# Holding back one tile's output product into the two gaps of the last tile

**Trace summary.** The page is one execution under the profiler, slowest core; times in us unless marked ns, Lnnn a source line. Parts: engine busy times, 40 slices in busy tenths (PEclk is TensorE's granted clock), DMA queues, the critical chain, the costliest instruction groups (busy, mean ns, idle before and its releaser), DMA issues.

```text
span 630.2 us, 22791 instructions
## 1 busy us (share of the span) xinstructions
PE 594.1 (94%) x10470; PEld 575.7 (91%) x10470; DVE 398.8 (63%) x672; ACT 218.3 (35%) x407; POOL 40.0 (6%) x67
## 2 busy tenths in 40 slices
PE   3668899999999999999999999999999999999997
PEld 3667789999999899999999989999999989999997
DVE  5987797884784775586684785586583362542616
ACT  4336545245243134134234134125133331322313
POOL 0000000300300200200300200200300200000000
PEclk9999799999999999999999999999999999999999
DMA  8551644031031030012021020102000000000000
GB/s 244 166 160 37 208 133 139 20 86 44 14 86 57 2 110 17 16 41 76 28 83 35 28 85 27 33 7 81 29 3 27 2 26 1 1 1 27 2 26 25
DMA packets 13329, 35.19 MB, mean 56 GB/s; under 512 B 1585, under 2 KB 7985, under 8 KB 11889
## 3 DMA queue, kind: packets, MB, share of 16 engines
q1 hardware_dynamic: 9776, 29.01, 15.7%
q10 hardware_dynamic: 3456, 4.72, 2.1%
HBM read 29.01 MB, written 4.72 MB: 54 GB/s over the span
## 4 chain that ended last, share of the span: by engine, by line
PE 86%; DVE 5%; issue 4%; ACT 3%; DMA 2%; SPq 0%; DVEq 0%; ACTq 0%
PE ps L818 86%; DMA w<-in_w_dram 1%; DVE gate L783 1%; DMA rk_next<-in_rk_dram 1%; DVE rk L609 1%; ACT fk L480 1%; ACT x2s L456 0%; DVE rk_next L609 0%; ACT fk L456 0%; DVE us L741 0%; ACT gate L456 0%; DVE wp L609 0%; DVE gate L609 0%; DVE at_next L668 0%; ACT us L456 0%
## 5 line engine op out<-in xcount | busy, mean ns | idle before, releaser
L818 PE MATMUL ps<-us,ch 128*128 128x256 f32 x1296 | 165.8, 283 | 2.0 <-DVE us L741 1.6
L818 PE MATMUL ps<-hid,ch 128*128 128x256 f32 x1296 | 165.5, 282 | 0.5 <-issue 0.5
L818 PEld LDWEIGHTS ps<-us,ch 128*128 128x128 f32 x1296 | 157.3, 188 | 4.1 <-DVE us L741 2.2
L818 PEld LDWEIGHTS ps<-hid,ch 128*128 128x128 f32 x1296 | 157.3, 188 | 1.6 <-issue 0.6
L720 DVE SCALAR_TENSOR_TENSOR hid<-ps,hid 128x512 fp32r<-128x512 f32 x72 | 49.8, 691 | 152.7 <-ACT hid L552 152.4
L552 ACT ACTIVATE hid<-ps 128x512 fp32r<-128x512 f32 x72 | 42.8, 595 | 157.7 <-PE ps L818 157.6
L783 DVE SCALAR_TENSOR_TENSOR gate<-xf,cw,gate 128x256 f32<-128x256 f32 x144 | 62.3, 479 | 2.4 <-ACT gate L532 1.5
L818 PE MATMUL ps<-rk 48*64 48x32 f32 (+1 forms) x2240 | 47.4, 243 | 16.9 <-DVE rk L609 12.3
L818 PEld LDWEIGHTS ps<-rk 48*64 48x64 f32 (+1 forms) x2240 | 44.0, 162 | 20.3 <-issue 18.5
L609 DVE TENSOR_TENSOR rk<-rk,wp 112x1024 f32<-112x1024 f32 x35 | 43.3, 1236 | 9.9 <-PE ps L818 9.8
L818 PE MATMUL ps<-outw,x2s 128*128 128x384 f32 x216 | 40.7, 339 | 2.2 <-ACT x2s L456 1.8
(11 more groups left out here) (86 smaller groups left out, 615.5 us busy)
## 6 DMA issues: line engine op xcount, KB each, us to landing
rk<-in_rk_dram SPq DMA_DIRECT2D x7, 896.0 KB, 6.6
w<-in_w_dram SPq DMA_DIRECT2D x12, 448.0 KB, 3.7
vs<-in_v_dram SPq DMA_DIRECT2D x12, 384.0 KB, 6.5
out_dram<-gate ACTq DMA_DIRECT2D x24, 192.0 KB, 1.9
rk_next<-in_rk_dram SPq DMA_DIRECT2D x5, 896.0 KB, 6.3
gate<-in_moe_w_ch_dram SPq DMA_DIRECT2D x6, 384.0 KB, 3.5
xf<-in_moe_w_ch_dram SPq DMA_DIRECT2D x6, 384.0 KB, 3.2
gate<-in_moe_w_tok_dram SPq DMA_DIRECT2D x2, 384.0 KB, 7.8
```

The source lines that it names most:

```text
L818: return nc.tensor.matmul(out, lhsT, rhs, start=start, stop=stop, skip_group_check=True, **kw)
```

**Timings so far.**

- time, median of 3 runs: 630.97 us (630.54, 630.97, 633.69)
- span of the profiled execution: 630.2 us
- PE busy: 594.1 us (94%)
- DVE busy: 398.8 us (63%)
- ACT busy: 218.3 us (35%)
- chain that ended last: PE 86%, DVE 5%, issue 4%, ACT 3%, DMA 2%
- granted TensorE clock, 608 to 624 us: 1.00
- granted TensorE clock, 72 to 76 us: 0.50
- granted TensorE clock, 64 to 68 us: 1.00

**Reference program.**

```python
h2 = np.maximum(u @ w_ch1, 0.0) @ w_ch2        # channel mixer, 384 -> 1536 -> 384
x = u + h2
for k in range(K):                             # 5 taps
    gate_pre += conv_w[k][None, None, :] * xp[:, k:k + S, :]
gate = 1.0 / (1.0 + np.exp(-gate_pre))
val = x @ w_val
return gate * val @ w_out
```

**Modification.**

`O.1.0` is taken out from behind `C2.2.2` and is cut in two halves of 128 rows: `O.1.0` takes the place of the 12 matmuls `N.2.0`, and `O.1.1` stands before `O.2.0`, where the 14 matmuls `N.2.1` were. Each half takes one use of the ring. The last tile gets an `x2` and a gate of its own (`x2_last`, `gate_last`), in memory that the attention no longer uses, so that `x2s` and `gate` stay with the last but one tile until its halves are done. The waits of `X` on the tile before fall away in the last tile.

```diff
-    C2.2.2 O.1.0 C1.2.4 C2.2.3 C1.2.5 C2.2.4 C2.2.5 X.2.0 tap.2.0 N.2.0 V.2.0 tap.2.1 tap.2.2 gate.2.0 tap.2.3
-    M.2.0 tap.2.4 gate.2.1 S.2.0 M.2.1 S.2.1 N.2.1 O.2.0
+    C2.2.2 C1.2.4 C2.2.3 C1.2.5 C2.2.4 C2.2.5 X.2.0 tap.2.0 O.1.0 V.2.0 tap.2.1 tap.2.2 gate.2.0 tap.2.3
+    M.2.0 tap.2.4 gate.2.1 S.2.0 M.2.1 S.2.1 O.1.1 O.2.0
...
+LAST = (B - 1, TILES - 1)
+PARTED = (B - 1, TILES - 2)
+
+def halves_of_rows(b, j, g):
+
+    return (g,) if (b, j) == PARTED else (0, 1)
...
-        for _n in range(RING_BANKS.get(_s[0], 0)):
+        for _n in range(1 if _s[0] == "O" and (_b, _s[1]) == PARTED else RING_BANKS.get(_s[0], 0)):
             RING_USE[(_b, _s[0], _s[1], _s[2] + _n)] = len(RING_USE)
...
-KEEP = (12, 14)
...
+        with ExitStack() as of_the_last_tile:
+            x2_last = of_the_last_tile.enter_context(nc.sbuf_tensor("x2_last", [P, 2, DT, TT], F32R))
+            gate_last = of_the_last_tile.enter_context(nc.sbuf_tensor("gate_last", [P, DT * TT], F32))
...
                 elif kind == "X":
-                    if (b, j) != (0, 0):
+                    if (b, j) not in ((0, 0), LAST):
                         before = (b, "O", j - 1, 1) if j else (b - 1, "O", TILES - 1, 1)
                         need(act, mm_done, ring_filled(RING_USE[before]))
                     if (b, j) == LAST:
                         act.wait_ge(x2_done, since(b, 2 * TILES, 2 * j + 1))
-                        for sc in range(2):
-                            act.wait_ge(out_dma[sc], since(b, TILES, j, times=16))
...
                 elif kind == "O":
                     need(act, gv_lo, since(b, 2 * TILES, 2 * j + 2))
-                    for sc in range(2 - ((b, j) == LAST)):
+                    for sc in halves_of_rows(b, j, g)[:1 if (b, j) == LAST else 2]:
                         use = RING_USE[(b, "O", j, sc)]
                         need(act, mm_done, ring_filled(use))
-                        copy(rows_out[:, sc, :], ps[:, RING + use % 2, 0:DM]).then_inc(ring_free[use % 2], 1)
-                    for sc in range(2):
+                        copy(rows_of(b, j)[:, sc, :], ps[:, RING + use % 2, 0:DM]).then_inc(ring_free[use % 2], 1)
+                    for sc in halves_of_rows(b, j, g):
...
-                elif kind == "N":
-                    for n in range(KEEP[g]):
-                        mm(ps[:, PAIR_BANK[0], 0:TT], wcols("ch1", HI, 0), h1[:, HI, 0, 0:TT], n == 0, n == KEEP[g] - 1)
...
                 elif kind == "O":
-                    sums = [(ps[:, RING + (use + sc) % 2, 0:DM],
-                             lambda a, kt, sc=sc: x2s[:, a, kt, sc * P:(sc + 1) * P],
-                             lambda a, kt: wcols("out", a, kt * DM, DM), True) for sc in range(2)]
+                    halves = halves_of_rows(b, j, g)
+                    sums = {sc: (ps[:, RING + RING_USE[(b, "O", j, sc)] % 2, 0:DM],
+                                 lambda a, kt, sc=sc: x2_of(b, j)[:, a, kt, sc * P:(sc + 1) * P],
+                                 lambda a, kt: wcols("out", a, kt * DM, DM), True) for sc in halves}
                     for part, kts in ((0, range(2)), (1, range(2, DT))):
-                        for sc, (bank, *rows) in enumerate(sums):
-                            if part == 0 and sc == 1:
-                                use = RING_USE[(b, "O", j, 1)]
+                        for sc, (bank, *rows) in sums.items():
+                            if part == 0 and sc != g:
+                                use = RING_USE[(b, "O", j, sc)]
                                 need(pe, ring_free[use % 2], ring_read(use - 2))
-                            if sc == 0:
+                            if sc == g:
                                 need(pe, gv_hi, since(b, 2 * TILES, 2 * j + part + 1))
                             hi_terms(bank, kts, *rows, part == 0)
```

More of the change, by code:

```diff
@@ L187 @@
         INTO[(_n, _s)] = sum(copies(n, name) for n, name in INTO if landing(n) == landing(_n))
-KEEP = (12, 14)
-LAST = (B - 1, TILES - 1)
 TOK1_CHUNKS = 2
@@ L235, in build @@
         gate = sb("gate", [P, DT * TT])
-        gate3 = gate[:, :].rearrange("p (d t) -> p d t", d=DT)
-        rows_out = gate[:, :].rearrange("p (s n) -> p s n", s=2)
         cw = sb("cw", [P, DT, TAPS])
@@ L272, in build, with x2_of, gate_of, rows_of @@
         x2s = sb("x2s", [P, 2, DT, TT], F32R)
+        def x2_of(b, j):
+            return x2_last if (b, j) == LAST else x2s
+        def gate_of(b, j):
+            return (gate_last if (b, j) == LAST else gate)[:, :].rearrange("p (d t) -> p d t", d=DT)
+        def rows_of(b, j):
+            return (gate_last if (b, j) == LAST else gate)[:, :].rearrange("p (s n) -> p s n", s=2)
         wt["val"], wt["out"] = sb("val", [P, 2, DT * DM], F32R), sb("outw", [P, 2, DT * DM], F32R)
@@ L527, in att, with first_taps @@
                     copy(xs[:, HI, 2 * i:2 * i + 2, :], ps[:, bank:bank + 2, 0:DM]).then_inc(xh_done, 1)
-            def first_taps(dts):
+            def first_taps(b, j, dts):
                 for dt in range(dts.start, dts.stop):
-                    ins = nc.scalar.activation(gate3[:, dt, :], xf[:, dt, 0:TT], ACT.Copy, scale=cw[:, dt, 0:1])
+                    ins = nc.scalar.activation(gate_of(b, j)[:, dt, :], xf[:, dt, 0:TT], ACT.Copy, scale=cw[:, dt, 0:1])
                 return ins
@@ L559, in dense @@
                         act.wait_ge(x2_done, since(b, 2 * TILES, 2 * j + 1))
-                        for sc in range(2):
-                            act.wait_ge(out_dma[sc], since(b, TILES, j, times=16))
                         for dt in range(2):
-                            first_taps(slice(dt, dt + 1)).then_inc(tap0_done, 1)
+                            first_taps(b, j, slice(dt, dt + 1)).then_inc(tap0_done, 1)
                     for n, part in enumerate(PARTS):
                         need(act, x2_done, since(b, 2 * TILES, 2 * j + n + 1))
-                        copy(x2s[:, HI, part, :], xf[:, part, HALO:]).then_inc(x2_hi, 1)
+                        copy(x2_of(b, j)[:, HI, part, :], xf[:, part, HALO:]).then_inc(x2_hi, 1)
                     if (b, j) == LAST:
-                        first_taps(slice(2, DT)).then_inc(tap0_done, 1)
+                        first_taps(b, j, slice(2, DT)).then_inc(tap0_done, 1)
                 elif kind == "tap" and g == 0 and (b, j) != LAST:
@@ L574, in dense @@
                         need(act, out_dma[sc], since(b, TILES, j, times=16))
-                    first_taps(slice(0, DT)).then_inc(tap0_done, 1)
+                    first_taps(b, j, slice(0, DT)).then_inc(tap0_done, 1)
                 elif kind == "gate":
                     need(act, tap_done, since(b, DVE_TAPS * TILES, DVE_TAPS * j + (8, 12)[g]))
-                    nc.scalar.activation(gate3[:, PARTS[g], :], gate3[:, PARTS[g], :], ACT.Sigmoid)\
+                    part = gate_of(b, j)[:, PARTS[g], :]
+                    nc.scalar.activation(part, part, ACT.Sigmoid)\
                         .then_inc(gate_done, 1)
@@ L583, in dense @@
                     need(act, ring_free[use % 2], ring_read(use))
-                    copy(x2s[:, HI, PARTS[g], :], gate3[:, PARTS[g], :]).then_inc(gv_hi, 1)
+                    copy(x2_of(b, j)[:, HI, PARTS[g], :], gate_of(b, j)[:, PARTS[g], :]).then_inc(gv_hi, 1)
                 elif kind == "O":
                     need(act, gv_lo, since(b, 2 * TILES, 2 * j + 2))
-                    for sc in range(2 - ((b, j) == LAST)):
+                    for sc in halves_of_rows(b, j, g)[:1 if (b, j) == LAST else 2]:
                         use = RING_USE[(b, "O", j, sc)]
                         need(act, mm_done, ring_filled(use))
-                        copy(rows_out[:, sc, :], ps[:, RING + use % 2, 0:DM]).then_inc(ring_free[use % 2], 1)
-                    for sc in range(2):
+                        copy(rows_of(b, j)[:, sc, :], ps[:, RING + use % 2, 0:DM]).then_inc(ring_free[use % 2], 1)
+                    for sc in halves_of_rows(b, j, g):
                         use = RING_USE[(b, "O", j, sc)]
@@ L595, in dense @@
                         act.dma_start(y_out[b, t0:t0 + P, :],
-                                      rows_out[:, sc, :]).then_inc(out_dma[sc], 16)
+                                      rows_of(b, j)[:, sc, :]).then_inc(out_dma[sc], 16)
             for kind, n, name in PROGRAM:
@@ L724, in low_part @@
                 need(dve, x2_hi, since(b, 2 * TILES, 2 * j + n + 1))
-                nc.vector.tensor_tensor(x2s[:, LO, PARTS[n], :], xf[:, PARTS[n], HALO:],
-                                        x2s[:, HI, PARTS[n], :].bitcast(F32), ALU.subtract).then_inc(x2_lo, 1)
+                x2 = x2_of(b, j)
+                nc.vector.tensor_tensor(x2[:, LO, PARTS[n], :], xf[:, PARTS[n], HALO:],
+                                        x2[:, HI, PARTS[n], :].bitcast(F32), ALU.subtract).then_inc(x2_lo, 1)
             def dense(b, kind, j, g):
@@ L774, in dense @@
                         need(dve, tap0_done, since(b, TILES, j + 1))
```

(16 more changed lines are left out.)

**After the run.** Change in run time: -0.45%.

| | before | after |
|---|---|---|
| median of 20 runs | 633.09 us | 630.22 us |
| ratio after to before | | 0.9955 (95% interval 0.9934 to 0.9975) |
| span of the profiled execution | 630.2 us | 628.5 us |

The kernel is 0.45% faster, between 0.25% and 0.66%. The kernel before took 630.97 us in the three runs that the prediction started from and 633.09 us in all 20, so the ratio is the figure to go by. One of the changed kernel's 20 executions took 1926.2 us, which no profile explains; the ratio leaves it out, the median of the other 19 is 630.15 us, and none of the 12 further executions of this kernel was over 633.18 us.

The account below looks back on a forecast made before the run. TensorE bounds up to the last mixer's end, then from 616 us the VectorE and ScalarE chain, and TensorE again from 623.83. Sum: 630.97 - 3.4 + 1.0 = 628.6 us, range 627.3 to 631.2.

Parts of the forecast that it names:

- The removed work: Between the mixer's steps, where TensorE bounds: taking out O.1's 18 matmuls (3.29 us) and the wait for a copy, -3.4 us.
- The first gap: Last tile, before V: nine held matmuls (1.7 us) replace a 1.57 us filler; V's first matmuls have slack, about 0.
- The second gap: Last tile, before O.2.0: O.1.1 waits for its ring bank and shifts O.2.0 to a bank read later, +1.0 us.
- The risk of a lower clock: TensorE's 1.2 us idle from 621.8 could slow the 27 last matmuls by 4.3 us, to 632.9 us; one chance in four.
- just under 0.5%: Whole kernel: the predicted gain's size, with chances of 0.27 for faster, 0.69 for the same and 0.04 for slower.

**Why the prediction was right.**

**The outcome.** The change made the kernel 0.45% faster (ratio 0.9955, interval 0.9934 to 0.9975). Main cause: the 18 matmuls of the held product no longer stand between the mixer's steps, where TensorE sets the pace, and run in two gaps where it had worked for nobody, which made the stretch that they left 3.51 us shorter. I measure by two stretches of the profile: the mixer stretch, from ScalarE's first copy into the last tile's `us` to the first addition into its `xf`, and the tail, from there to the end. The mixer stretch fell from 33.17 to 29.66 us. Of these 3.51 us the tail gave back 1.04. The difference of the two, 2.47 us, is 0.39% of the profiled span and lies within the interval of the times.

**The removed work** was put at -3.4 us and measured -3.51. With the product cut in halves but left in its place the stretch was 32.78 us, so the matmuls are 3.12 us of it and the wait for a copy of the result 0.39. The cut would have removed that wait without any move. The new memory for the last tile brought nothing by itself: in the same run the tail was 14.43 us.

**The first gap** was put at about 0. With only the first half held back, the tail was 14.39 us against 14.40 before. The half takes 1.73 us where the fillers took 1.57, and behind the fillers the product with `w_val` (V) had waited 0.28 us for ScalarE's copy of its input, so the difference vanished in that slack: V started 2.30 us after the addition into `xf` in the changed kernel, and 2.35 us after it before.

**The second gap** was put at +1.0 us and measured +1.04, and by the mechanism that the forecast named. The held half takes its turn among the two PSUM banks, so it waits for the multiplication that reads V's first bank, and the last product, moved on by one bank, waits for the multiplication that reads V's last third. With the half in an idle bank and outside the turn, the tail was 14.40 us again with all of its work still there. With the idle bank but the turn kept, it stayed at 15.43. So the shift of the last product alone is enough for the loss. The late start of the half alone wasn't tried; in the changed kernel the held half ended where the last product could start anyway (1.86 us from 620.22, the multiplication's end at 622.02), so both waits end together, and counting 1.0 us once for the two was right. A bank outside the two was there to take, since the filler matmuls had used bank 4 before. The Trainium skill, "PSUM — Partial Sum Buffer", Specifications (TRN2), gives 8 banks per partition; no run here counts them.

**The risk of a lower clock** was given one chance in four and didn't come: the granted clock was 1.00 up to the end of the last product, which took 3.42 us against 3.43 before, and again in a second profile. Filling the hole of 1.04 us that the changed kernel has before its second held half left the tail at 15.40 us. A lower clock can come at this place, though: with both fillers taken out of the kernel before, it fell to 0.50 in the one profile taken and the last product took 4.96 us. With either one filler left it took 3.40. That the number of holes decides this is not shown: at 220 us, far ahead of the change, a hole of 1.28 us was followed by a clock of 0.50 in one profile and of 1.00 in another.

**The size.** The predicted 628.6 us came from a base of 630.97; beside the changed kernel the kernel before measured 633.09, and the changed one 630.22, which the range of 627.3 to 631.2 held. From 633.09 the same sum gives 630.7, so the 1.6 us between forecast and measurement come from the base. The predicted step was -0.38% and the measured one -0.45% with 0.25% to 0.66% as its interval. That the gain would be "just under 0.5%" is borne out by the estimate only; the interval reaches over that line.

**What to carry to other kernels.**

Replace filler matmuls by work taken from a stretch that TensorE bounds, and expect the time of that work there, start to start, minus what the new place can't hide. Before work is moved into a gap, look which buffer it writes: a use inserted in a rotation of two banks waits for the reader two places ahead and moves all later uses on by one, which can cost more than the gap had to give. If a bank is idle, put the moved work there, outside the rotation; here that gave the traced tail its 1.05 us back, though the times didn't resolve it.

**What the runs showed of the hardware.**

Most of the scatter of the times arises far ahead of the change. Over the 14 profiles of this study the first product of the channel mixer started between 91.15 and 96.99 us, and the token product (the first layer of the mixer, 36 matmuls of 384 columns) at about 220 us took 6.5 to 6.6 us in eleven and 8.1 us in three, with a granted clock of 0.57 in the changed kernel's profile. The last two stretches of one kernel repeated within 0.06 us, and differed by up to 0.10 us between kernels that are alike in them, though the spans of one kernel differed by up to 5.0 us. For changes of 1 us the stretch of the trace decides, not the times.

TensorE kept its clock over one hole of 1.85 us before the last product in two profiles and lost it after two, of 1.68 and 1.85 us, 3.8 us of work apart, in the one profile taken: granted 0.90 and then 0.50, 1.5 us lost. The length of a hole alone doesn't decide. Before the token product at 220 us a hole of 1.28 us was followed by a granted clock of 0.50 and 8.09 us in one profile and by 1.00 and 6.52 us in another, and a hole of 1.78 us by 1.00 and 6.59 us in a third, in kernels that are alike there. What decides it stays open. The 14 fillers in the second gap of the kernel before were not needed in the two profiles taken without them: the tail was 14.43 and 14.37 us, against 14.40 with them.
